# Gated attention and two feed-forward layers on one core: two homes for the sums, one for the decays, later weights, feed forward three steps ahead

## The diff under test

The sums sS get two homes (by the block's parity) in place of one; the decays `ba` one in place of two, so that the next block's alpha is loaded only after the last use of this one's, and its issue moves from the end of a unit's first part to right behind the store of the queries. From block one on, the sums are stored ahead of the key ends (`write_e`). In the prelude's second unit, weight groups 3 to 5 are issued behind the second (3, 4) and third pair's tokens (5), and queries and keys of the next block at its end; groups 6 and 7 are issued in unit zero. Groups 3 and 4 are split in steps 1 and 3 of unit zero. Feed forward runs LAG = 3 steps ahead, with four homes of g_hi and g_lo. GpSimd multiplies the queries of a pair one step earlier in the prelude, and takes the third input chunk in step 12 in place of 13.

```diff
-LAG = 2
+LAG = 3
+GSLOTS = 4
...
-        g_hi, g_lo = sb("g_hi", [P, 3, U], F32R), sb("g_lo", [P, 3, U], F32R)
-        ba = [sb("ba0", [P, 2, ROWS, D]), sb("ba1", [P, 2, ROWS, D])]
+        g_hi, g_lo = sb("g_hi", [P, GSLOTS, U], F32R), sb("g_lo", [P, GSLOTS, U], F32R)
+        ba = sb("ba", [P, 2, ROWS, D])
...
-        sS = sb("sS", [P, GROUPS * (SUB * ROWS + SUB)])
+        sS = [sb("sS0", [P, GROUPS * (SUB * ROWS + SUB)]), sb("sS1", [P, GROUPS * (SUB * ROWS + SUB)])]
...
-        W_SPLIT = {(-2, 11): 0, (-2, 12): 1, (-2, 13): 2, (-1, 13): 3, (-1, 14): 4, (0, 5): 5, (0, 8): 6, (0, 11): 7}
+        W_SPLIT = {(-2, 11): 0, (-2, 12): 1, (-2, 13): 2, (0, 1): 3, (0, 3): 4, (0, 5): 5, (0, 8): 6, (0, 11): 7}
...
             def next_alpha(b):
-                if b >= 2:
-                    sp.wait_ge(s_qt, 3 * (b - 1))
-                    sp.wait_ge(s_kh, 5 * (b - 1))
-                    sp.wait_ge(s_dpad, b - 1)
-                if b < UNITS:
-                    raw(sp, ba[b % 2], alpha, b, s_ra[b % 2])
+                sp.wait_ge(s_qt, 3 * b)
+                sp.wait_ge(s_kh, 5 * b)
+                sp.wait_ge(s_dpad, b)
+                raw(sp, ba, alpha, b, s_ra)
...
                     load_kS(n + 1)
                     load_tm(n + 1)
-                    next_q(b + 1)
+                    if u == -1:
+                        load_w(sp, 3)
+                        load_w(sp, 4)
+                    if u == 0:
+                        load_w(sp, 6)
+                    if u > 0:
+                        next_q(b + 1)
                     load_kS(n + 2)
-                    gap(a)
-                    load_S(n + 2)
-                    load_v(n + 2)
-                    load_tm(n + 2)
-                    if b + 1 < UNITS - 1:
+                    if u == -1:
+                        load_v(n + 2)
+                        load_tm(n + 2)
+                        load_w(sp, 5)
+                        load_S(n + 2)
+                        gap(a)
+                    else:
+                        gap(a)
+                        load_S(n + 2)
+                        load_v(n + 2)
+                        load_tm(n + 2)
+                    if u == 0:
+                        load_w(sp, 7)
+                    if u > 0 and b + 1 < UNITS - 1:
                         next_k(b + 1)
                     load_kS(n + 3)
                     load_S(n + 3)
                     load_v(n + 3)
                     load_tm(n + 3)
-                    next_alpha(b + 1)
+                    if u <= 0:
+                        next_q(b + 1)
+                        next_k(b + 1)
...
                     write_k(b)
                     write_q(b)
+                    if unit_ok(b + 1):
+                        next_alpha(b + 1)
+                    if b:
+                        write_S(b)
                     write_e(b)
                     load_kS(n)
                     load_tm(n)
...
-                    write_S(b)
+                    if b == 0:
+                        write_S(b)
...
-                for j in {-2: (3, 4, 5), -1: (6, 7)}.get(u, ()):
-                    load_w(sp, j)
...
-                if i == 0 and b:
-                    dve.wait_ge(s_So, 128 * b)
+                if i == 0 and b >= 2:
+                    dve.wait_ge(s_So, 128 * (b - 1))
                 nc.vector.reduce_sum(sums, of, axis=AX.X).then_inc(s_red, 1)
...
-                if unit_ok(a) and part == 0:
+                if a == 0:
+                    if s == 0:
+                        from_chunk(0)
+                    if part == 2 and k + 1 < PAIRS:
+                        from_chunk(k + 1)
+                elif unit_ok(a) and part == 0:
                     from_chunk(PAIRS * a + k)
...
-                if unit_ok(a) and s in (8, 11, 13):
-                    input_chunk(a, {8: 0, 11: 1, 13: 2}[s])
+                if unit_ok(a) and s in (8, 11, 12):
+                    input_chunk(a, {8: 0, 11: 1, 12: 2}[s])
```

More of the change, by code:

```diff
@@ L151, in gated_attention_ffn @@
         staged = x_mid[:, 0:5].rearrange("p u c t -> p (u c t)")
-        ring = [ba[0][:, :, :, :].rearrange("p h r d -> p (h r d)")[:, j * DM:(j + 1) * DM] for j in range(3)] + \
+        ring = [ba[:, :, :, :].rearrange("p h r d -> p (h r d)")[:, j * DM:(j + 1) * DM] for j in range(3)] + \
                [prod[:, :, :, :].rearrange("p h r d -> p (h r d)")[:, j * DM:(j + 1) * DM] for j in range(3)]
@@ L158, in groups @@
             return t.rearrange("p h (g r) d -> p (h g) r d", r=SUB)
-        bq6, bk6, ba6 = [groups(x) for x in bq], [groups(x) for x in bk], [groups(x[:, :, :, :]) for x in ba]
+        bq6, bk6, ba6 = [groups(x) for x in bq], [groups(x) for x in bk], groups(ba[:, :, :, :])
         prod6 = groups(prod[:, :, :, :])
-        sS6 = sS[:, :].rearrange("p (g x) -> p g x", g=GROUPS)
-        sSh = sS[:, :].rearrange("p (h x) -> p h x", h=2)
+        sS6 = [x[:, :].rearrange("p (g x) -> p g x", g=GROUPS) for x in sS]
+        sSh = [x[:, :].rearrange("p (h x) -> p h x", h=2) for x in sS]
         d_q = nc.dram_tensor("d_q", [2, PAIRS, U, D], F32, kind="Internal")
@@ L170, in gated_attention_ffn @@
         s_pzero, s_ident, s_i2, s_const, s_dzero = (sem(x) for x in ("s_pzero", "s_ident", "s_i2", "s_const", "s_dzero"))
-        s_rq, s_rk, s_ra = ([sem(f"{x}{j}") for j in range(2)] for x in ("s_rq", "s_rk", "s_ra"))
+        s_rq, s_rk = [sem("s_rq0"), sem("s_rq1")], [sem("s_rk0"), sem("s_rk1")]
+        s_ra = sem("s_ra")
         s_prod, s_red = sem("s_prod"), sem("s_red")
@@ L299, in write_S @@
                         dst = d_p[t0 + i * ROWS:t0 + (i + 1) * ROWS].rearrange("j p c i -> (p c) j i")
-                        src = sSh[i:P:4, h, 0:ROWS * ROWS].rearrange("p (j i) -> p j i", j=ROWS)
+                        src = sSh[b % 2][i:P:4, h, 0:ROWS * ROWS].rearrange("p (j i) -> p j i", j=ROWS)
                         sp.dma_start(dst[:, :, i * ROWS:(i + 1) * ROWS], src).then_inc(s_So, 16)
@@ L425, in _ @@
             raw(sp, bk[0], k, 0, s_rk[0])
-            raw(sp, ba[0], alpha, 0, s_ra[0], (2, 3))
+            raw(sp, ba, alpha, 0, s_ra, (2, 3))
             sp.wait_ge(s_pzero, 1)
@@ L431, in _ @@
             next_k(1)
-            next_alpha(1)
             for u in range(-2, UNITS - 1):
@@ L595, in down @@
             def down(s):
-                f, u, slot = s % FS, s // FS, s % 3
+                f, u, slot = s % FS, s // FS, s % GSLOTS
                 pe.wait_ge(s_glo, s + 1)
@@ L719, in g_high @@
                 act.wait_ge(s_g, s + 1)
-                if s >= 3:
-                    act.wait_ge(s_g_free, s - 2)
-                copy(g_hi[:, s % 3, :], h_ps[:, s % HBANKS, 0:U], scale=1.0 if s < L2 else 1.0 / 6.0).then_inc(s_ghi, 1)
+                if s >= GSLOTS:
+                    act.wait_ge(s_g_free, s - GSLOTS + 1)
+                copy(g_hi[:, s % GSLOTS, :], h_ps[:, s % HBANKS, 0:U], scale=1.0 if s < L2 else 1.0 / 6.0).then_inc(s_ghi, 1)
             def finish(u):
@@ L743, in _ @@
             raw(act, bq[0], q, 0, s_rq[0])
-            raw(act, ba[0], alpha, 0, s_ra[0], (0, 1))
+            raw(act, ba, alpha, 0, s_ra, (0, 1))
             load_v0(0)
@@ L788, in row @@
                     keys, each = bk6[b][:, :, 0:i + 1, :], bq6[b % 2][:, :, i:i + 1, :].to_broadcast([P, GROUPS, i + 1, D])
-                    of, sums = prod6[:, :, 0:i + 1, :], sS6[:, :, i:i + ROWS * i + 1:ROWS]
+                    of, sums = prod6[:, :, 0:i + 1, :], sS6[b % 2][:, :, i:i + ROWS * i + 1:ROWS]
                 else:
@@ L792, in row @@
                     keys, each = bk[b][:, :, 0:j, :], bq[b % 2][:, :, i:i + 1, :].to_broadcast([P, 2, j, D])
-                    of, sums = prod[:, :, 0:j, :], sSh[:, :, i:i + ROWS * (j - 1) + 1:ROWS]
+                    of, sums = prod[:, :, 0:j, :], sSh[b % 2][:, :, i:i + ROWS * (j - 1) + 1:ROWS]
                 nc.vector.tensor_tensor(of, keys, each, ALU.mult).then_inc(s_prod, 1)
                 dve.wait_ge(s_prod, ROWS * b + i + 1)
-                if i == 0 and b:
-                    dve.wait_ge(s_So, 128 * b)
+                if i == 0 and b >= 2:
+                    dve.wait_ge(s_So, 128 * (b - 1))
                 nc.vector.reduce_sum(sums, of, axis=AX.X).then_inc(s_red, 1)
@@ L921, in g_low @@
                 dve.wait_ge(s_ghi, s + 1)
-                high = g_hi[:, s % 3, :].bitcast(F32)
+                high = g_hi[:, s % GSLOTS, :].bitcast(F32)
                 if s < L2:
-                    ins = nc.vector.tensor_tensor(g_lo[:, s % 3, :], h_ps[:, s % HBANKS, 0:U], high, ALU.subtract)
+                    ins = nc.vector.tensor_tensor(g_lo[:, s % GSLOTS, :], h_ps[:, s % HBANKS, 0:U], high, ALU.subtract)
                 else:
-                    ins = nc.vector.scalar_tensor_tensor(g_lo[:, s % 3, :], h_ps[:, s % HBANKS, 0:U], 1.0 / 6.0, high,
+                    ins = nc.vector.scalar_tensor_tensor(g_lo[:, s % GSLOTS, :], h_ps[:, s % HBANKS, 0:U], 1.0 / 6.0, high,
```

(21 more changed lines are left out.)

## What the kernel has to compute

```python
# q, k, v, alpha: (4, 8, 768, 48); state per head is 48 x 48
for t in range(768):
    state = alpha[t, :, None] * state + outer(k[t], v[t])
    y[t] = q[t] @ state
x = y as (3072, 384)
h = x @ w_in;  g = where(h >= 1, h, where(h <= -1, 0, (h + 1)**2 / 4));  x = g @ w_out      # 384 -> 2048 -> 384
h = x @ w_in2; g = h * clip(h + 3, 0, 6) / 6;                            out = g @ w_out2
```

## Baseline

| | before |
|---|---|
| time, median of 3 runs | 1098.16 us (1097.37 to 1101.97) |
| profiled execution | 1102.61 us, span 1100.8 us |
| TensorE busy | 958.7 us (87% of the span) |
| VectorE busy | 592.6 us (54%) |
| ScalarE busy | 438.4 us (40%) |
| GpSimd busy | 254.6 us (23%) |
| chain that ended last | PE 71%, DVE 8%, issue 6%, SPq 5%, DMA 5%, POOL 4% |

### One profiled run, no edit

One profiled execution on the slowest core, in us unless ns is written; L12 is line 12 of the kernel. 1 busy time (PEld: TensorE's weight loads), 2 busy tenths in 40 slices (PEclk: granted clock), 3 DMA queues, 4 the chain that ended last, 5 costly groups with the idle time before them and its releaser, 6 DMA issues.

```text
span 1100.8 us, 24100 instructions
## 1 busy us (share of the span) xinstructions
PE 958.7 (87%) x9864; PEld 931.0 (85%) x9864; DVE 592.6 (54%) x1176; ACT 438.4 (40%) x849; POOL 254.6 (23%) x296
## 2 busy tenths in 40 slices
PE   0124788699797897999999999999999999999998
PEld 0124788599697796999999999999999999999998
DVE  6647669476674674674874447633333333333332
ACT  0101445255344344455455555433333333333333
POOL 4442614412412412412330024301101010101000
PEclk9999989799899799899999999999999999999999
DMA  9474653244243244244324404100000000000000
GB/s 230 107 148 101 160 114 105 43 106 123 57 107 94 56 106 110 47 116 98 63 83 70 93 9 129 52 1 22 1 22 5 18 23 1 22 1 23 1 22 22
DMA packets 164910, 74.62 MB, mean 68 GB/s; under 512 B 132864, under 2 KB 150976, under 8 KB 164800
## 3 DMA queue, kind: packets, MB, share of 16 engines
q1 hardware_dynamic: 161296, 69.54, 26.6%
q10 hardware_dynamic: 3504, 3.54, 1.6%
HBM read 51.12 MB, written 20.74 MB: 65 GB/s over the span
## 4 chain that ended last, share of the span: by engine, by line
PE 71%; DVE 8%; issue 6%; SPq 5%; DMA 5%; POOL 4%; ACT 1%; ACTq 0%; DVEq 0%; POOLq 0%
PE h_ps L572 11%; PE acc_ps L572 11%; PE h_ps L573 11%; PE h_ps L574 11%; PE acc_ps L573 10%; PE acc_ps L574 10%; SPq L301 3%; DMA d_e<-prod 2%; PE at_ps L479 2%; PE at_ps L514 2%; DVE prod L794 2%; DVE prod L820 1%; DVE sS L798 1%; DMA d_p<-sS 1%; PE at_ps L460 1%
## 5 line engine op out<-in xcount | busy, mean ns | idle before, releaser
L918 DVE SCALAR_TENSOR_TENSOR h_ps<-g,h_ps 128x384 f32<-128x384 f32 x256 | 143.6, 561 | 292.8 <-ACT g L715 179.1
L638 ACT ACTIVATE g_hi<-h_ps 128x384 fp32r<-128x384 f32 x256 | 125.8, 491 | 189.5 <-DVE h_ps L918 189.5
L572 PE MATMUL h_ps<-x_hi,wa_hi 128*128 128x384 f32 x384 | 136.0, 354 | 37.9 <-POOL x_lo L1052 37.9
L715 ACT ACTIVATE g<-h_ps,half_bias 128x384 f32<-128x384 f32 x128 | 74.5, 582 | 170.2 <-PE h_ps L574 170.1
L572 PE MATMUL acc_ps<-g_hi,wb_hi 128*128 128x384 f32 x384 | 137.6, 358 | 2.6 <-DVE wb_lo L875 1.4
L573 PE MATMUL acc_ps<-g_lo,wb_hi 128*128 128x384 f32 x384 | 131.5, 342 | 0.0
L573 PE MATMUL h_ps<-x_lo,wa_hi 128*128 128x384 f32 x384 | 131.5, 342 | 0.0
L574 PE MATMUL acc_ps<-g_hi,wb_lo 128*128 128x384 f32 x384 | 131.5, 342 | 0.0
L574 PE MATMUL h_ps<-x_hi,wa_lo 128*128 128x384 f32 x384 | 131.2, 342 | 0.0
L574 PE MATMUL acc_ps<-wa_hi,g_lo 128*128 128x384 f32 x384 | 128.3, 334 | 0.0
L572 PE MATMUL h_ps<-x_hi,wb_hi 128*128 128x384 f32 x384 | 128.3, 334 | 0.0
(11 more groups left out here) (129 smaller groups left out, 1732.1 us busy)
## 6 DMA issues: line engine op xcount, KB each, us to landing
pT<-d_p SPq DMA_DIRECT2D x32, 168.0 KB, 2.9
x_mid<-in_k SPq DMA_DIRECT2D x32, 144.0 KB, 3.3
d_k<-x_mid SPq DMA_DIRECT2D x16, 288.0 KB, 2.5
d_e<-prod SPq DMA_DIRECT2D x16, 288.0 KB, 3.1
kS<-d_e SPq DMA_DIRECT2D x64, 72.0 KB, 2.5
tm<-d_q SPq DMA_DIRECT2D x64, 72.0 KB, 2.5
tm<-d_k SPq DMA_DIRECT2D x64, 72.0 KB, 2.5
ba<-in_alpha SPq DMA_DIRECT2D x30, 144.0 KB, 3.1
```

The costliest lines, as they stand in the source:

```text
L572: nc.tensor.matmul(out_ap, hi_l, hi_r, start=start, stop=False, skip_group_check=True)
L638: return nc.scalar.activation(dst, src, ACT.Copy, **kw)
L715: nc.scalar.activation(g[:, s % 2, :], h_ps[:, s % HBANKS, 0:U], ACT.Relu, bias=half_bias[:, 1:2], scale=1.0).then_inc(s_sq, 1)
L918: nc.vector.scalar_tensor_tensor(full, g[:, s % 2, :], ops[0], full, ops[1], ops[2]).then_inc(s_g, 1)
```

## Expected

TensorE was taken to bound the first half, except stops at units' first products and in the prelude. Terms: 26 + 8 + 12 - 2 - 5 - 2 = 37 us gained, so 1061 us, 8 in 10 between 1041 and 1084.

## Timing with the edit

Change in run time: -2.9%.

The changed kernel takes 1068.51 us (median of 4 runs, 1066.65 to 1069.68); the kernel before, beside it, 1099.93 us. The ratio is 0.9714 (95% interval 0.9684 to 0.9744): about 31 us faster. The profiled span fell from 1100.8 to 1066.0 us.

The account below looks back on a forecast made before the run.

Parts of the forecast that it names:

- What bounds the kernel and which chain ends the stop: First half: TensorE-bound except stops, 37.9 us over four, each behind the sums' store, VectorE's first row and GpSimd's second decay.
- The second home takes the store out of the chain: At the four stops for x_lo: a second sS buffer frees the next block's first row from waiting for the sums' store.
- the rival of a late alpha: Single alpha buffer lands late every unit, holding GpSimd before x_lo; TensorE stops some 12 us in seven units, about 1110 us; slower 0.07.
- Some 3 us left of each stop, 26 us gained: At the four stops for x_lo: first row and its decay remain, some 3 us each, so 26 us gained.
- the additions of unit zero: In unit zero: additions wait about 5 us more, since block one's sums are issued before the key-end store.
- Shorter stops give 8 us of clock back: Around the four stops the clock is 0.70 to 0.92 against 1.00 between; shorter stops return about 8 us.
- Prelude: 12 us gained, 2 lost to alpha, 5 to the additions: Prelude tokens skip three weight loads, about 12 us gained; alpha before key-end store costs about 2, unit zero's additions about 5.
- Two more weight splits in unit zero cost 2 us: Inside unit zero, where VectorE is nearly full, two more weight splits cost some 2 us.
- Three steps ahead leaves little of each stop and is worth little in the second half: Feed forward three ahead: TensorE asks a step earlier, some 3 us left per stop; little worth in the busy second half.

## Looking back

### Why the prediction was right

The main cause of the measured 31 us (34.8 us between the two traces): TensorE's stops for the low half (x_lo) of the third input chunk, at the ends of units 0 to 3, fell from 37.9 us (8.02 to 10.86 each) to 16.1 us. At the ends of units 1 to 3 they no longer include the store of the row sums, and 2.35 us each are left; at the end of unit 0 it is still 9.04 us. Two parts of the change each cut that chain. Taking the chunk in step 12, ahead of GpSimd's second decay, gave by itself a ratio of 0.9834, of the whole change's 0.9714. Without it (and with the up products two steps ahead, which that place needs) the rest of the change, the new prelude included, gave 0.9727, with stops of 3.14 us in units 1 to 3, since there the sums are stored ahead of the key ends. With both cuts and two steps ahead there is no such stop in units 1 to 3, and the ratio is 0.9594. The second part of the gain is the prelude: with the weight loads put back ahead of the tokens the ratio is 0.9792, so the new order there is worth some 8.6 us.

Point by point:

- *What bounds the kernel and which chain ends the stop* (TensorE stops for x_lo behind the store, the first row's sum and a second decay on GpSimd). Right. TensorE's busy time hardly changed (958.7 to 956.0 us), and the stop's chain after the change is one decay pair and the subtraction. GpSimd held x_lo behind a decay that waited for VectorE, in program order. The Trainium skill (Perfetto Trace Analysis, section Per-engine timelines) says that ScalarE, VectorE and GpSimd are strictly first in, first out; the trace agrees: x_lo started at 282.94 us before the change, right behind the second decay pair, and at 264.28 us after it, right behind the first.
- *The second home takes the store out of the chain.* The effect came, but the second home was not needed for it. With a single home and all else of the change the kernel took 1068.75 us (0.9708). The store is out of the way because its issue begins 11.0 us before the sum is due (251.5 and 262.5 us); before the change it began at 271.6 us, when the sum was due at 272.2, and the sum waited until 278.5. (The second home with the old order of stores was not run.) The single alpha buffer costs no wait either: it is refilled 13 us ahead of its first use, so the rival of a late alpha did not come about.
- *Some 3 us left of each stop, 26 us gained.* Near: 2.35 us in units 1 to 3 and 21.8 us gained in all. Mis-sized was unit 0's end, 9.04 us: its key ends are stored behind the eight issues of the sums (5.32 us), and the next first row waits 7.82 us for them. The forecast had charged that order to the additions of unit zero alone.
- *Shorter stops give 8 us of clock back.* Too high by about three times. By the clock in the 10 us behind each stop (0.72, 0.85, 0.71 and 0.71 before, 0.76 and three times 0.83 after) I estimate that 2.6 us came back, and TensorE's busy time fell by 2.7 us. The forecast took its loss from stretches that hold the stops themselves: from 200 to 220 us, at 0.70, TensorE was busy for 13.77 us only, and a low clock costs nothing while it waits. A stop of 2.35 us still lost clock: behind that of unit 1's end it was 3 us at 0.51, that is the lower of the two levels, 1.2 GHz, as behind the 8.02 us before (0.52). With two steps ahead there is no stop in units 1 to 3 and the clock stays at 1.00. The Trainium skill (TensorE: Matmul & The Clock Gate, Part 1: The HAM clock gate) says that the gate passes half or all of the pulses by how busy the array has been recently; the trace agrees, in those two levels.
- *Prelude: 12 us gained, 2 lost to alpha, 5 to the additions.* Right: the first up product came 12.55 us earlier, the key-end store 2.1 us later (43.43 against 41.33 us), and the additions waited 5.72 us against 0.17. The net at unit 0's first down product, 5.83 us with the up product done in advance, was forecast as 5.
- *Two more weight splits in unit zero cost 2 us.* Too low: a stop of 4.30 us is new there, for products that VectorE makes behind the split in step 1, which takes it 2.95 us.
- *Not in the forecast:* unit 0 ran 6.62 us faster (95.98 to 89.36 us), of which its last stop gave 1.33. A stop of 5.76 us for the second pair's key ends is gone, since their load no longer stands behind weight groups 6 and 7; a wait of 1.94 us for VectorE's state is gone too, and TensorE's busy time in the unit is 2.0 us less. Against these stand the 4.30 us of the split. This is read from the traces; no run put these groups back alone.
- *Three steps ahead leaves little of each stop and is worth little in the second half.* The second half is right: from unit 7's first down product to the end it is 447.73 and 446.11 us, and the difference is the up product done in advance (1.57 us). That TensorE asks for the third chunk a step earlier was seen but not priced, and it costs. With two steps ahead and nothing else undone the kernel took 1056.08 us (0.9594 against 0.9714), some 13 us less: TensorE then asks when x_lo is there. A gain had to come from waits for g_lo, of which there were none to remove: with two steps ahead no down product waits for it.

The forecast of 1061 us lay 7.5 us below the 1068.5 measured. It is in part luck that it came so near: the stops gave 4 us less than the 26 forecast (most of that at unit 0's end, 1.33 where about 7 were counted), the clock 5 less than 8, and the splits cost 2 more, while the 5.76 us of the second pair's key ends, which the forecast did not hold, made up for half of it.

### What to carry to other kernels

Before buying a second buffer to free an engine from a store, see whether the store can simply be issued earlier in the queue that sends it. Here, with that done, taking the second buffer away again cost nothing that could be measured (0.9708 against 0.9714); the price was paid in the first units, where another transfer then had to wait (5.72 and 7.82 us). Running further ahead helps only against a wait that is there, and it makes every input due earlier: here a third step cost some 13 us. When one in-order engine holds a short urgent operation behind a long one that waits, moving the urgent one up a slot can pay: here that one line gave 18 us. And to price a low clock, count it only where the engine is busy.

### What the runs showed that was not expected

- A stop of 2.35 us cost TensorE as much clock as one of 8.02 us (3 us at 0.51 and 0.52), and less than those of 8.71 to 10.86 us (over 10 us, 0.83 against 0.71 to 0.72). So a remaining short stop cost 4 to 5 us a unit (71.4 to 72.2 us against 66.9 to 67.6 us without it), about twice its own length. With one home and the old order of stores a stop of the same 2.35 us was followed by the full clock, so its length alone does not decide; what does is open.
- VectorE's wait for the store of the sums, up to 10.8 us at a time, cost time even where TensorE's stop for x_lo stayed at 2.35 us: with one home and the old order of stores, units 1 to 3 took 74.8 to 75.7 us against 71.4 to 72.2 us. TensorE spent it in smaller waits, above all 2.2 to 2.3 us a unit for VectorE's state against 0.5 to 0.6 us.
- Eight stores of 18 KB hold SyncE's queue 5.3 us by their issue alone, more than the 2.0 to 3.3 us that one took to land in the trace before; the key ends' store behind them was issued that much later (108.34 us, where the sums' issue began at 102.93).
